# Adding the identity to the chain's matrices one tick sooner, ahead of the output's copy and the late preparations

## The chip, the cores and the metric

One Trainium2 chip, one core. The time is device microseconds of one execution of the whole program; lower is better.

## What is computed

The reference has three stages: a linear-attention recurrence over 768 time steps, a mixture of four attention experts, and a mixer of tokens and channels. The change touches the first stage only:

```python
for t in range(S):                       # S = 768, for 4 x 8 heads of width D = 40
    y[:, :, t] = einsum('bhd,bhde->bhe', rt, state)
    Sa = einsum('bhde,bhe->bhd', state, at)
    state_decay = state * wt[:, :, None, :] - einsum('bhd,bhe->bhde', Sa, bt)
    state = state_decay + einsum('bhd,bhe->bhde', vt, kt)
```

The kernel works it out in chunks of 32 steps. The effect of a chunk on the state is one matrix, identity plus a low-rank part, and one added term.

## The kernel before, in words

**Tiling.** Up to three heads make a group of 120 rows (the last group of a block has two heads, 80 rows); there are 11 groups (`UB`). 128 time steps make a block; there are 6 blocks. A unit is one group in one block, 66 in all, block after block, so a unit's predecessor in time is 11 units earlier. 

**Ticks.** All engines run the same loop over ticks `k`, as a hand-written software pipeline. In tick k the unit k is turned and scored (names `turn`, `scores`, masks `lmat`, `rvmat`), the unit k-1 is solved (`values`, `solve`, `turn_solved`, `moves`), the unit k-2 walks its state through its four chunks (`advance` on TensorE, L516; `advanced` on VectorE, L746), and the unit k-3 is put out (`reads`, `outputs`, copy `ystage`, L807). The recurrence takes some 520 us of the trace from tick 0 on; the two other stages follow behind a barrier.

**The chain.** TensorE's `moves(k-1)` (L499 to L506) is nearly the last work of tick k: it writes, for each of four chunks, the low-rank matrix into columns 0 to R of a bank of the PSUM tile `cbank`, and the added term into columns 128 on. Behind it in tick k come only `outputs(k-3)` (L567, L571, L575). VectorE then writes `phi` = matrix plus identity for all four chunks with one instruction (L758, 120 x 480 elements), which it issues as the first work of the next tick. Then, for each chunk in turn, TensorE multiplies `phi` with the state (`advance`, two matmul passes, L516) and VectorE scales and masks the sum into the next state (`advanced`, L746). `advance(s, 0)` has the tile `carry` or `phi` in its names (cbank<-carry,phi); chunks 1 to 3 are cbank<-stt,phi.

**Order of the queues.** TensorE's order in a tick is: turn (L441, L442), turn of the corrections (L547), values (L471), advance 0, scores L (L459), the small products (L431), scores RV (L459), advance 1, solve (L481), advance 2, reads (L556), turned states (L528), advance 3, corrections (L539), turn of the solution (L489), moves, outputs. VectorE's order is: phi, advanced 0, mask `lmat`, advanced 1, mask `rvmat`, advanced 2 and 3, `prefix` scan, mask `rumat`, `suffix` scan, `nutk`, the rest of one preparation (L730, L731, L735), the copy `ystage`, and then any further preparations of this tick. A preparation of a unit is `prefix` (L714), `suffix` (L722), reciprocal, copy, and `scale` (L735). `prep_units(k)` gives one unit per tick, but three in ticks 0 to 3: 16 to 18, 19 to 21, 22 to 24, 25 to 27; the second and third of these are the late preparations behind `ystage`. Ticks up to 383 us have a preparation, later ones none. GpSimd works on each preparation (`scale_keys`, L359, L361); ScalarE masks its result (`mask_small`, L638) for the small products one tick later.

**Buffers and waits.** `phi` has two buffers by parity of the unit. Four PSUM banks `rot` go round among the other products; a product waits for the drain of the one four places before. In ticks with small products, scores RV follow four places behind scores L when there are three of them (ticks 0 to 4), so that they wait for the mask `lmat`. The semaphore `chain_full` counts TensorE's steps of the chain, `chain_free` VectorE's; `moves(n)` waits until all of unit n-1 is through, `advance(s, 0)` until `phi` is written:

```python
dve.wait_ge(chain_full, chain_base(s) + 1)          # VectorE: moves(s) are done
until(chain_free, chain_base(s) + 1 + c)            # TensorE, advance(s, c)
```

Of the kernel before, what the change touches and what calls it, by code (L numbers as in the profile page):

```python
# [21 lines left out]
CPB = P // C  # L22
# [5 lines left out]
RW = [D * n for n in HEADS]  # L28
# [12 lines left out]
def unit(n):  # L41

    return n // UB, n % UB
# [16 lines left out]
def prep_units(k):  # L60

    late = {-3: (11, 16), 0: (16, 19), 1: (19, 22), 2: (22, 25), 3: (25, 28)}
    if k in late:
        return range(*late[k])
    n = k + LEAD + 4
    return range(n, n + 1) if 0 <= n < UB or 28 <= n < NUNIT else range(0)
# [16 lines left out]
def recurrence(nc, sems, em1, em2, rz, wz, vn, consts, x_dram, tri_dram, inv_dram, wqkvg, shared):  # L83

    cmask_d, bd_d, hm_d, id_d, ones_d, eye_d = consts
    ident, xin, wraw, x_in, wraw_in = shared
# [3 lines left out]
    def live(n):  # L90
        return 0 <= n < NUNIT
# [3 lines left out]
    for k in ticks:  # L95
        a, m, s, y = k, k - 1, k - 2, k - 3
# [9 lines left out]
    def chain_base(n):  # L106

        return 5 * n - max(0, n - LASTB)
# [4 lines left out]
    with ExitStack() as ctx:  # L113
# [33 lines left out]
        phi = sb("phi", [P, 2, CPB, 3 * D])  # L147
# [10 lines left out]
        cbank = ctx.enter_context(nc.psum_tensor("cbank", [P, CPB, 512], F32))  # L158
# [13 lines left out]
        chain_full, chain_free = sem("chain_full"), sem("chain_free")  # L172
# [33 lines left out]
        def _(sp):  # L206
# [71 lines left out]
            for k in ticks:  # L278
# [41 lines left out]
                if live(y):  # L320
                    u, g = unit(y)
                    R = RW[g]
                    sp.wait_ge(free_v, v_pos["Y", y] + 1)
                    sp.dma_start(x_dram[u * P:(u + 1) * P, RMAX * g:RMAX * g + R], ystage[:, y % 3, 0:R])\
                      .then_inc(y_out[y % 3], 16)
# [19 lines left out]
        def _(pool):  # L345
# [5 lines left out]
            def scale_keys(n):  # L351
                u, g = unit(n)
                R, q, i = RW[g], n // PER, n % PER
                if i == 0:
# [337 lines left out]
        @block.vector  # L692
        def _(dve):
            v = nc.vector
            dve.wait_ge(ones_in, 16)

            def got(step):
                dve.wait_ge(full, pos[step] + 1)
                return rot[pos[step] % RING]

            def masked(dst, step, nh):

                o = got(step)[:, 0:nh * C].rearrange("p (j t) -> p j t", t=C)
                to = [P, nh, CPB, C]
                m = cmask[:, :].rearrange("p (c t) -> p c t", t=C)
                v.tensor_tensor(dst.rearrange("p j (c t) -> p j c t", t=C), o.unsqueeze(2).to_broadcast(to),  # L706
                                m.unsqueeze(1).to_broadcast(to), ALU.mult).then_inc(free_v, 1)

            def prep_prefix(n):
                u, g = unit(n)  # L710
                R, q, i = RW[g], n // PER, n % PER
                if i == 0:
                    dve.wait_ge(wz_in[q % PW], (q // PW + 1) * 16)
                v.tensor_tensor_scan(prefix[0:R, n % 2, :], decay[0:R, q % PW, i * CC:(i + 1) * CC], ones_at[0:R, :], 0.0,  # L714
                                     ALU.mult, ALU.add).then_inc(prep_step, 1)

            def prep_suffix(n):
                u, g = unit(n)
                R, q, i = RW[g], n // PER, n % PER
                if n >= PX:  # L720
                    dve.wait_ge(scaled, n - PX + 1)
                v.tensor_tensor_scan(suffix[0:R, n % PX, ::-1], decay[0:R, q % PW, i * CC:(i + 1) * CC][:, ::-1],  # L722
                                     ones_at[0:R, ::-1], 0.0, ALU.mult, ALU.add)

            def prep_scale(n):
                u, g = unit(n)
                R = RW[g]
                pre = prefix[0:R, n % 2, :].rearrange("p (c w) -> p c w", w=CW)
                dve.wait_ge(prep_step, 2 * n + 1)
                v.reciprocal(rtotal[0:R, n % 2, :], pre[:, :, C]).then_inc(prep_step, 1)  # L730
                v.tensor_copy(total[0:R, u, g, :], pre[:, :, C])  # L731
                if n >= PS:
                    dve.wait_ge(free_a, a_pos["TR", n - PS] + 1)
                dve.wait_ge(prep_step, 2 * n + 2)
                v.tensor_tensor(scale[0:R, n % PS, :].rearrange("p (c w) -> p c w", w=C), pre[:, :, 0:C],  # L735
                                rtotal[0:R, n % 2, :].unsqueeze(2).to_broadcast([R, CPB, C]), ALU.mult).then_inc(scanned, 1)

            def advanced(s, c):
                if c >= steps_of(s):
                    return  # L740
                u, g = unit(s)
                R = RW[g]
                to = (u * CPB + c + 1) // CPB
                dve.wait_ge(chain_full, chain_base(s) + 2 + c)
                dve.wait_ge(scanned, to * UB + g + 1)
                v.scalar_tensor_tensor(state(s, c + 1), cbank[0:R, c, P:P + R], total[0:R, to, g, (c + 1) % CPB:(c + 1) % CPB + 1],  # L746
                                       bd[0:R, 0:R], ALU.mult, ALU.mult).then_inc(chain_free, 1)

            inv_done = 0
            for k in range(FIRST, NUNIT + 3):  # L750
                a, s, y, n = k, k - 2, k - 3, next(iter(prep_units(k)), -1)
                if k == 0:
                    dve.wait_ge(consts_in, 3 * 16)
                if live(s):
                    u, g = unit(s)
                    R = RW[g]
                    dve.wait_ge(chain_full, chain_base(s) + 1)
                    v.tensor_tensor(phi[0:R, s % 2, :, 0:R], cbank[0:R, :, 0:R],  # L758
                                    ident[0:R, 0:R].unsqueeze(1).to_broadcast([R, CPB, R]), ALU.add).then_inc(chain_free, 1)
                    advanced(s, 0)  # L760
                if live(a):
                    u, g = unit(a)
                    masked(lmat[:, a % 2, 0:HEADS[g], :], ("L", a), HEADS[g])
                for t in INV_STEPS if k == INV0 else []:
                    if t == C - 1:
                        dve.wait_ge(mats_in, (len(TG) + 1) * 16)
                    w = C - t
                    prod = outer[:, 0:t * w].rearrange("p (s x) -> p s x", x=w)
                    inv_done += 1
                    v.tensor_tensor(prod, mats[:, 0:t, t:t + 1].to_broadcast([P, t, w]),  # L770
                                    invs[:, t:t + 1, t:C].to_broadcast([P, t, w]), ALU.mult).then_inc(inv_step_v, 1)
                    dve.wait_ge(inv_step_v, inv_done)
                    tgt = invs[:, 0:t, t:C]
                    inv_done += 1
                    v.tensor_tensor(tgt, tgt, prod, ALU.subtract).then_inc(inv_step_v, 1)
                    dve.wait_ge(inv_step_v, inv_done)
                    if t == 1:
                        dve.sem_inc(inverted, 1)
                if live(s):
                    advanced(s, 1)  # L780
                if live(a):
                    u, g = unit(a)
                    masked(rvmat[:, a % RING, 0:HEADS[g], :], ("RV", a), HEADS[g])
                if live(s):
                    advanced(s, 2)
                    advanced(s, 3)
                if live(n):
                    prep_prefix(n)
                if live(y):
                    u, g = unit(y)  # L790
                    masked(rumat[:, y % 2, 0:HEADS[g], :], ("RU", y), HEADS[g])
                if live(n):
                    prep_suffix(n)
                if live(s):
                    u, g = unit(s)
                    R = RW[g]
                    v.tensor_tensor(nutk[:, s % 2, 0:R], got(("U", s))[:, 0:R], nwu[:, s % 2, 1, 0:R], ALU.add)\
                     .then_inc(free_v, 1)
                if live(n):
                    prep_scale(n)  # L800
                if live(y):
                    u, g = unit(y)
                    R = RW[g]
                    o = own_heads(got(("Y", y)), HEADS[g])
                    if y >= 3:
                        dve.wait_ge(y_out[y % 3], y // 3 * 16)
                    v.tensor_tensor(ystage[:, y % 3, 0:R].rearrange("p (j x) -> p j x", x=D), o,  # L807
                                    scalet[:, y % (RING + 1), 0:R].rearrange("p (j x) -> p j x", x=D), ALU.mult).then_inc(free_v, 1)
                for x in prep_units(k)[1:]:
                    prep_prefix(x)  # L810
                    prep_suffix(x)
                    prep_scale(x)
# [862 lines left out]
```

## Time and profile before

| | us |
|---|---|
| median of 3 runs | 1246.15 (1245.80 to 1246.78) |
| the profiled execution's own time | 1243.43 |
| its span, first to last instruction | 1241.6 |
| TensorE (PE) busy | 1131.3 (91%) |
| VectorE (DVE) busy | 645.8 (52%) |
| ScalarE (ACT) busy | 471.3 (38%) |
| GpSimd (POOL) busy | 341.8 (28%) |
| mean granted TensorE clock | 0.981 |

All times in the rows are microseconds from the start of the span. PE is TensorE's matmuls, PEld its weight loads, which run ahead of the matmuls. "Idle before" is how long an engine stood still before a group, and the arrow names what ended it.

### The profile page before, as it was taken

To read this page: it belongs to the slowest core of one execution; us is meant where nothing else is said; L and a number is where in the kernel's file an instruction comes from. 1 tells how busy PE (TensorE), PEld (TensorE's weight loads), DVE (VectorE), ACT (ScalarE), POOL (GpSimd) and SP (SyncE) were. 2 spreads that over 40 slices of the span, in tenths; PEclk is the share of its full clock that TensorE was granted. 3 is DMA by queue.
4 is the path that set the end of the run, shared out by engine and by line. 5 is a ranking of instruction groups with operands and counts; after the bars stand their busy time and mean duration, and the time that the engine had idled before them with its cause. 6 is when DMAs were issued, how large, how long until landed. Compare 5 with 4: busy or idle time off the path is not lost.

```text
span 1241.6 us, 29701 instructions
## 1 busy us (share of the span) xinstructions
PE 1131.3 (91%) x11950; PEld 979.7 (79%) x11950; DVE 645.8 (52%) x1756; ACT 471.3 (38%) x1380; POOL 341.8 (28%) x576
## 2 busy tenths in 40 slices
PE   2189999999999999996877999998999999999998
PEld 1167888888888888884766798997989979889898
DVE  8966666667665554553664344433455434454111
ACT  6143444444444332323554334333344333443211
POOL 6248648459386282100360000000000000000000
PEclk9989999999999999997889999999999999999999
DMA  8454363453643512222231000001000010000000
GB/s 191 135 137 109 85 175 84 117 147 84 161 111 83 132 50 79 55 83 61 73 120 39 1 1 12 12 2 49 1 11 12 1 50 1 11 12 1 12 12 22
DMA packets 101117, 78.65 MB, mean 63 GB/s; under 512 B 68109, under 2 KB 92677, under 8 KB 100981
## 3 DMA queue, kind: packets, MB, share of 16 engines
q1 hardware_dynamic: 100980, 76.76, 23.2%
q8 instruction: 95, 1.56, 0.5%
q14 instruction: 42, 0.34, 0.1%
HBM read 62.58 MB, written 14.16 MB: 62 GB/s over the span
## 4 chain that ended last, share of the span: by engine, by line
PE 43%; DVE 5%; ACT 4%; issue 1%; DMA 0%; SPq 0%; ACTq 0%; DVEq 0%
PE bank L1051 23%; PE ybank L1051 10%; PE bank L1212 3%; PE bank L1197 2%; DVE mx L1512 2%; PE sbank L1186 1%; ACT probs L1368 1%; PE sbank L1187 1%; PE ybank L1288 1%; DVE h L1531 1%; ACT h L1375 1%; DVE on L1525 1%; ACT qks L1351 1%; PE bank L1225 1%; PE sbank L1189 0%
## 5 line engine op out<-in xcount | busy, mean ns | idle before, releaser
L1051 PE MATMUL bank<-us,wc 128*128 128x256 f32 x1152 | 151.6, 284 | 0.0
L1051 PE MATMUL ybank<-wc,h 128*128 128x320 f32 x864 | 144.5, 314 | 0.0
L1051 PEld LDWEIGHTS bank<-us,wc 128*128 128x128 f32 x1152 | 142.8, 189 | 1.6 <-issue 0.5
L1531 DVE SCALAR_TENSOR_TENSOR h<-bank,h 128x512 fp32r<-128x512 f32 x72 | 49.8, 691 | 179.3 <-ACT h L1375 179.3
L1111 POOL CAST qks<-qks 64x384 fp32r<-64x384 f32 x24 | 12.1, 503 | 443.6 <-ACT qks L1351 443.1
L1051 PEld LDWEIGHTS ybank<-wc,h 128*128 128x128 f32 x864 | 129.0, 189 | 0.2
L1368 ACT ACTIVATE probs<-sbank,nm 128x128 f32<-128x128 f32 (+5 forms) x84 | 53.3, 635 | 127.5 <-DVE nm L1513 127.5
L746 DVE SCALAR_TENSOR_TENSOR stt<-cbank,total,bd 120x120 f32<-120x120 f32 (+1 forms) x198 | 67.0, 339 | 58.0 <-PE cbank L516 47.8
L387 POOL TENSOR_TENSOR invs<-invs,outer 128x31 f32<-128x31 f32 (+15 forms) x155 | 85.9, 554 | 12.1
L382 POOL TENSOR_TENSOR outer<-mats,invs 128x31 f32<-128x31 f32 (+15 forms) x155 | 80.5, 519 | 19.0 <-DMA invs<-in_eye 9.6
L348 POOL TENSOR_TENSOR amask<-pack,hm 120x384 f32<-120x384 f32 (+1 forms) x66 | 54.5, 827 | 110.8 <-PE rot L459 110.6
L1375 ACT ACTIVATE h<-bank 128x512 fp32r<-128x512 f32 x72 | 43.0, 597 | 107.5 <-PE bank L1051 105.8
L516 PE MATMUL cbank<-stt,phi 120*120 120x120 f32 (+1 forms) x374 | 79.3, 294 | 1.6 <-DVE stt L746 1.2
L807 DVE TENSOR_TENSOR ystage<-rot,scalet 128x120 f32<-128x120 f32 (+1 forms) x66 | 18.4, 279 | 107.2 <-PE rot L575 107.2
L359 POOL TENSOR_TENSOR pack<-pack,suffix 120x256 f32<-120x256 f32 (+1 forms) x66 | 47.1, 713 | 97.6 <-DVE scale L735 71.4
L1051 PE MATMUL bank<-xts,wqkv 128*128 128x384 f32 x256 | 56.7, 366 | 16.1 <-DVE xts L1468 12.5
L648 ACT ACTIVATE alv<-rot 128x120 f32<-128x120 f32 (+1 forms) x66 | 17.6, 266 | 137.2 <-PE rot L442 137.2
L431 PE MATMUL rot<-amaskn,pack 120*32 120x96 f32 (+1 forms) x528 | 25.4, 282 | 43.7 <-DVE rvmat L706 19.7
L638 ACT ACTIVATE amaskn<-pack,hm 120x128 f32<-120x128 f32 x192 | 61.8, 391 | 8.7 <-POOL pack L361 8.7
L516 PEld LDWEIGHTS cbank<-stt,phi 120*120 120x120 f32 (+1 forms) x374 | 53.0, 181 | 13.1 <-DVE stt L746 6.7
L1051 PEld LDWEIGHTS bank<-xts,wqkv 128*128 128x128 f32 x256 | 47.1, 203 | 19.2 <-DVE xts L1468 14.0
L1512 DVE TENSOR_REDUCE mx<-sbank 128x1 f32<-128x128 f32 (+5 forms) x84 | 52.0, 619 | 19.1 <-PE sbank L1189 18.3
(155 smaller groups left out, 2669.8 us busy)
## 6 DMA issues: line engine op xcount, KB each, us to landing
pack<-in_em SPq DMA_DIRECT2D x17, 720.0 KB, 6.5
rmask<-in_rz SPq DMA_DIRECT2D x60, 180.0 KB, 2.6
pack<-in_em SPq DMA_DIRECT2D x60, 120.0 KB, 2.2
decay<-in_wz SPq DMA_DIRECT2D x17, 255.0 KB, 4.3
vtok<-in_vn SPq DMA_DIRECT2D x6, 640.0 KB, 5.5
probs<-x_scratch SPq DMA_DIRECT2D x4, 960.0 KB, 5.4
out<-yst SPq DMA_DIRECT2D x24, 160.0 KB, 1.9
x_scratch<-ystage SPq DMA_DIRECT2D x60, 60.0 KB, 1.6
```

The lines of the kernel that those rows point to most:

```text
L348: return nc.gpsimd.tensor_tensor(dst, src.unsqueeze(1).to_broadcast([R, nh, P]), hm[0:R, 0:nh].unsqueeze(2).to_broadcast([R, nh, P]), ALU. ...
L359: nc.gpsimd.tensor_tensor(kx, kx, suf.unsqueeze(1).to_broadcast([R, 2, CPB, C]), ALU.mult)
L382: nc.gpsimd.tensor_tensor(prod, mats[:, 0:t, t:t + 1].to_broadcast([P, t, w]), invs[:, t:t + 1, t:C].to_broadcast([P, t, w]), ALU.mult).th ...
L387: nc.gpsimd.tensor_tensor(tgt, tgt, prod, ALU.subtract).then_inc(inv_step, 1)
L516: mm(cbank[0:R, c, P:P + R], phi[0:R, s % 2, c, 0:R], state(s, c), start=False, stop=True, skip_group_check=True).then_inc(chain_full, 1)
L638: last = cp(amaskn[0:R, f % PF, j, :], pack1[0:R, f // PER % P1, f % PER, AVEC, :], ACT.Copy, scale=hm[0:R, j:j + 1])
L746: v.scalar_tensor_tensor(state(s, c + 1), cbank[0:R, c, P:P + R], total[0:R, to, g, (c + 1) % CPB:(c + 1) % CPB + 1], bd[0:R, 0:R], ALU.mu ...
L1051: m = nc.tensor.matmul(o, l, rr, start=first and n == 0, stop=last and n == len(pairs) - 1)
L1368: cp(prob[:, n % 2, 0:w], score_bank(a, n)[:, 0:w], ACT.Exp, bias=nm[:, n % 2, :], scale=SCORE_SCALE, accum_out=sums[:, n % 8:n % 8 + 1]). ...
L1375: cp(h2[:, i % 3, 0, :, :], o, ACT.Relu).then_inc(free_a, 1)
L1512: then(v.reduce_max(mx[:, n % 2, :], score_bank(a, n)[:, 0:w], AX.X))
L1531: v.scalar_tensor_tensor(h2[:, i % 3, 1, :, :], o, 0.0, f(h2[:, i % 3, 0, :, :]), ALU.max, ALU.subtract)\
```

## The change

VectorE's instruction that writes `phi` moves from the head of the tick after `moves` to the end of the same tick, ahead of the copy `ystage` and of the late preparations. It now stands behind the tick's first preparation (`prep_scale(n)`) where there is one, behind `nutk` where there is none, and its wait for `moves` moves with it. `advanced(s, 0)` becomes the first work of a tick. No other engine's program changes.

```diff
             for k in range(FIRST, NUNIT + 3):
-                a, s, y, n = k, k - 2, k - 3, next(iter(prep_units(k)), -1)
+                a, m_, s, y, n = k, k - 1, k - 2, k - 3, next(iter(prep_units(k)), -1)
...
                 if live(s):
-                    u, g = unit(s)
-                    R = RW[g]
-                    dve.wait_ge(chain_full, chain_base(s) + 1)
-                    v.tensor_tensor(phi[0:R, s % 2, :, 0:R], cbank[0:R, :, 0:R],
-                                    ident[0:R, 0:R].unsqueeze(1).to_broadcast([R, CPB, R]), ALU.add).then_inc(chain_free, 1)
                     advanced(s, 0)
...
                 if live(n):
                     prep_scale(n)
+                if live(m_):
+                    u, g = unit(m_)
+                    R = RW[g]
+                    dve.wait_ge(chain_full, chain_base(m_) + 1)
+                    v.tensor_tensor(phi[0:R, m_ % 2, :, 0:R], cbank[0:R, :, 0:R],
+                                    ident[0:R, 0:R].unsqueeze(1).to_broadcast([R, CPB, R]), ALU.add).then_inc(chain_free, 1)
                 if live(y):
```

## Rows read from the trace of the kernel before

**Rows 1.** Busy time by stretch: PE, PEld, DVE, ACT, POOL, then clock, DMA, GB/s.

```profile
155.00:186.00 31.00, 31.00 (x488) 25.90 (x489) 21.70 (x67) 14.22 (x51) 13.92 (x27) 1.00 0.69 174
```

**Rows 2.** Who waited for the tile phi: weight loads, total us, times.

```profile
  PEld cbank L516: 7.9, 10
```

**Rows 3.** Timeline of an ordinary tick: start, duration, engine, line, instruction.

```profile
101.49 0.39 PE L506 MATMUL cbank<-nwu,kbc 32*120 32x120 f32 x8
...
103.83 0.28 DVE L807 TENSOR_TENSOR ystage<-rot,scalet 128x120 f32<-128x120 f32 x1 [1.03 <-PE rot L575]
...
104.02 0.65 DVE L758 TENSOR_TENSOR phi<-cbank,ident 120x480 f32<-120x480 f32 x1
...
104.04 0.75 PEld L471 LDWEIGHTS rot<-vtok,lmat 128*128 128x128 f32 x6
...
104.72 0.28 PEld L516 LDWEIGHTS cbank<-carry,phi 120*120 120x120 f32 x2
```

**Rows 4.** Timeline, weight loads of two other ticks, at 142 and at 172.

```profile
142.48 0.75 PEld L471 LDWEIGHTS rot<-vtok,lmat 128*128 128x128 f32 x6
...
143.30 0.28 PEld L516 LDWEIGHTS cbank<-carry,phi 120*120 120x120 f32 x2
...
171.93 0.75 PEld L471 LDWEIGHTS rot<-vtok,lmat 128*128 128x128 f32 x6
...
172.60 0.29 PEld L516 LDWEIGHTS cbank<-carry,phi 120*120 120x120 f32 x2
```

**Rows 5.** Timeline of the tick at 309, where VectorE comes late.

```profile
310.41 0.28 PEld L516 LDWEIGHTS cbank<-carry,phi 120*120 120x120 f32 x2 [0.36 <-DVE phi L758]
```

**Rows 6.** Timeline of ticks 1 and 2: late preparations of units 20 and 21.

```profile
64.99 0.43 DVE L714 TENSOR_TENSOR_SCAN prefix<-decay,ones_at 120x136 f32<-120x136 f32 x1
...
67.10 0.62 PE L506 MATMUL cbank<-nwu,kbc 32*120 32x120 f32 x8
...
68.19 0.64 DVE L758 TENSOR_TENSOR phi<-cbank,ident 120x480 f32<-120x480 f32 x1
...
70.43 0.34 DVE L746 SCALAR_TENSOR_TENSOR stt<-cbank,total,bd 120x120 f32<-120x120 f32 x1 [1.59 <-PE cbank L516]
...
71.55 0.16 PEld L459 LDWEIGHTS rot<-rmask,pack 120*32 120x32 f32 x8
```

**Rows 7.** The suffix scan of all preparations: ns min/median/max.

```profile
L722 DVE TENSOR_TENSOR_SCAN suffix<-decay,ones_at x66: 406/462/1639, 5.4 to 382.9; 120x136 f32<-120x136 f32 x60, 80x136 f32<-80x136 f32 x6
```

**Rows 8.** Timeline of ticks 2 and 3: late preparations of units 23 and 24.

```profile
79.59 0.28 PEld L516 LDWEIGHTS cbank<-carry,phi 120*120 120x120 f32 x2 [2.78 <-DVE phi L758]
...
80.10 0.34 DVE L746 SCALAR_TENSOR_TENSOR stt<-cbank,total,bd 120x120 f32<-120x120 f32 x1 [0.56 <-PE cbank L516]
...
81.04 0.16 PEld L459 LDWEIGHTS rot<-rmask,pack 120*32 120x32 f32 x8 [0.40 <-DVE lmat L706]
```

**Rows 9.** Timeline of ticks 3 and 4: late preparations of units 26 and 27.

```profile
94.21 0.28 DVE L735 TENSOR_TENSOR scale<-prefix,rtotal 120x128 f32<-120x128 f32 x1
...
95.11 0.28 PEld L516 LDWEIGHTS cbank<-carry,phi 120*120 120x120 f32 x2 [2.48 <-DVE phi L758]
...
95.68 0.34 DVE L746 SCALAR_TENSOR_TENSOR stt<-cbank,total,bd 120x120 f32<-120x120 f32 x1 [0.62 <-PE cbank L516]
...
96.80 0.25 PEld L459 LDWEIGHTS rot<-rmask,pack 120*32 120x32 f32 x8
```

**Rows 10.** Timeline of the last two ticks in which a state advances.

```profile
563.84 0.28 PEld L516 LDWEIGHTS cbank<-carry,phi 120*120 120x120 f32 x2 [0.57 <-DVE phi L758]
...
572.18 0.22 PEld L516 LDWEIGHTS cbank<-carry,phi 80*80 80x80 f32 x2 [0.90 <-DVE phi L758]
```

**Rows 11.** Busy time by stretch, columns as in Rows 1: ticks 2 and 3, and the slow-clock stretches.

```profile
72.00:81.60 9.60, 6.64 (x104) 5.23 (x105) 7.41 (x23) 5.07 (x20) 4.53 (x7) 1.00 0.56 128
81.60:91.80 10.20, 10.20 (x82) 8.25 (x82) 3.79 (x14) 3.84 (x12) 1.35 (x5) 0.51 0.39 116
...
566.30:569.70 3.40, 3.40 (x53) 2.08 (x45) 1.02 (x3) 0.84 (x2) 0.00 (x0) 0.52 0.00 0
```

## The prediction

> **What bounds the kernel now.** I read the busy time by stretch first. In a stretch of ordinary ticks TensorE shows 31.00 of 31 us busy at the full clock, VectorE 21.70 [rows 1]: the recurrence runs at TensorE's pace, and VectorE's work counts only where TensorE waits for it. The list of who waits for `phi` names ten waits of weight loads, 7.9 us together [rows 2]. The timeline says where they are: 2.78 and 2.48 us at ticks 3 and 4 [rows 8, 9], 0.57 and 0.90 us in the last two ticks of the chain [rows 10], 0.36 us at 310 [rows 5]; the other five are small.
>
> The list hides something, since it leaves out waits too short to count. In the ordinary tick [rows 3] `moves` end at 101.88, VectorE waits 1.03 us for the output and copies it at 103.83, and `phi` runs from 104.02 to 104.67. Advance 0 loads its weights at 104.72, 0.05 us after `phi`. So `phi` gates it, though the weight loads of `values` (104.04) cover nearly all of it. I went through the ticks whose advance 0 stands from 104.72 to 556.46, 61 of them, for the distance from the first load of `values` to that of advance 0. In 45 it is 0.68 or 0.69; in ten, where `phi` ended early, 0.67 (171.93 to 172.60); in five, 0.82 (142.48 to 143.30), because the unit turned there has two heads and TensorE arrives sooner [rows 3, 4]; the tick at 310 is the 61st. 0.67 us is what TensorE needs by itself.
>
> **The change, part by part.** Nothing is added or removed; one instruction of 0.65 us and its wait change places on VectorE. No DMA and no other queue moves.
>
> *Ordinary ticks.* `phi` can start when `moves` are done, 101.9 in [rows 3], into VectorE's wait for the output; the copy still starts when the output is there. If VectorE comes too late for that, the copy is 0.65 us later, and its bank is wanted only by scores L behind advance 0. Gain: 45 times 0.015 (0.68 or 0.69 less 0.67), 0.7 us; five times 0.15, 0.75 us; at 310 VectorE is late with its preparation, so that `phi` can only take the copy's place, and of the 0.36 us [rows 5] I take 0.2. Sum 1.6 us. What follows advance 0 hangs on it or is TensorE's own, so I let it all count. Bounds: 0, if a later wait in each tick takes it back, and 1.9.
>
> *Ticks 1 and 2: a loss.* VectorE now does units 20 and 21 from 64.99 to 68.19, then `phi` [rows 6]. After, the wait for `moves`, which end at 67.72, stands ahead of both. VectorE idles from 65.07, writes `phi` from 67.76 to 68.40, and then needs up to 3.20 us for the two: until 71.6. Drain 0 of tick 2 started at 70.43 after waiting 1.59 us, so it is 1.2 us late; mask `lmat` follows it, and scores RV need that bank. RV was loaded at 71.55 and comes at 72.45 at worst, 0.9 us late. The shortest scan in the trace takes 0.41 us against 0.86 in these two preparations [rows 7]; with one scan at that price the loss is 0.45. I take 0.6, between the two: GpSimd has by then finished unit 19, so that the first of them may run alone.
>
> The Trainium skill, SBUF — State Buffer, section "Who interferes with whom", says that a VectorE instruction with two SBUF inputs contends with GpSimd's reads, and one with at most one SBUF input outside the 2-port modes does not. By that rule the scans may shorten where GpSimd is idle and the moved `phi` (one input in PSUM) cannot be stretched; if both preparations ran alone, the loss would vanish, and the sum would be 0.6 us better. I keep the middle, as the scans' lengths stand in rows and GpSimd's position after the change does not.
>
> *Ticks 2 to 4: two gains, each smaller than the stall it removes.* At tick 3 TensorE waits 2.78 us for `phi`, because units 23 and 24 are prepared ahead of it [rows 8]. After, `phi` is written before them and advance 0 does not wait. But VectorE must still do both preparations before drain 0, and `lmat` behind it gates scores RV. So the stall goes to RV. VectorE saves only its own idle time between `phi` and drain 0: 0.56 us plus the hand-over, 0.6 us (RV from 81.04 to 80.45, before the shift of the tick ahead). At tick 4 [rows 9] the preparations end at 94.49; drain 0 can start at 94.4 instead of 95.68, `lmat` follows without the wait for scores L, and RV, now at 96.80, can be loaded at 95.3: 1.5 us. Bound from below: 1.27, the drain's own shift. Ticks 1 to 4 together: 0.6 + 1.5 - 0.6 = 1.5 us, between 0.9 and 2.1.
>
> *The end of the chain.* In the last two such ticks nothing covers `phi`: advance 0 waits 0.57 and 0.90 us [rows 10], and what follows is a ladder of product and drain, at whose end the next stages start behind a barrier. After, `phi` is written during the outputs. All of it counts: 1.5 us; matmuls beginning a little behind their loads could make it 1.1.
>
> *Sum.* 1.6 + 1.5 + 1.5 = 4.6, rounded to 4.5 us. The durations come from the profiled execution (1243.43 us, span 1241.6), which the change would take to 1238.9. The median of the runs is 2.7 us above it; I carry the difference over: 1246.15 - 4.5 = **1241.7 us**. 0.2%, about what a measurement of this kernel can tell from no change, is 2.5 us.
>
> **The rivals.**
>
> *The clock comes back (1238.8 us).* TensorE's granted clock was 0.51 from 81.6 to 91.8, after the 2.8 us stall, and 0.52 from 566.3 to 569.7, after the waits of the last ticks [rows 11]: the lower of its two levels, 1.2 GHz. If shorter stalls keep the clock up in one of these, work of 3.4 us takes 1.7, and in the long one up to 5 us come back; I price it at 3 us beyond the forecast. For: the waits at the end get shorter by 1.5 us. Against: at tick 3 the stall is only moved and split. The Trainium skill, TensorE: Matmul & The Clock Gate, Part 1, calls the low clock the default and says that activity releases it; the rows agree in direction.
>
> *Absorbed (1244.6 us).* The hundredths in ordinary ticks vanish in the next wait, and ticks 1 to 4 come to nothing; only the 1.5 us at the end stay. For: 31.00 of 31 us busy leaves no room in sight, and 0.015 us is at the resolution of the rows. Against: what follows advance 0 hangs on it.
>
> *Slower (1248.7 us).* The wait put ahead of units 20 and 21 makes a new stall of up to 0.9 us at 71.6, and the clock falls there, one stretch sooner. From 72.0 to 81.6 TensorE has 6.64 us of work at the full clock [rows 11]; at half of it that is 6.6 us more, of which the 2.6 us stall of tick 3 swallows up to 2.6: 5.3 in the middle. VectorE's head start then gains nothing in ticks 3 and 4, the rest of the recurrence 3.1 us, so about +2.5. It decides from the point at which the low clock starts before 75. For: the same kind of stall preceded the drop at 81.6. Against: the new stall is a third of that one.
>
> **How the numbers follow.** Forecast 0.62 (own range 1240.0 to 1243.6), clock comes back 0.10, absorbed 0.22, slower 0.06. The bounds of the terms give gains from 2.0 (0 + 0.9 + 1.1) to 5.5; the range runs from the clock rival to a little past the absorbed one, 1238.5 to 1245.3, and leaves out the slower one and the tails. Faster by over 0.2% takes the forecast but for its edge and the clock rival, 0.70; within 0.2% 0.24; slower 0.06.
>
> **What would show it.** In the profile after: `phi` starts 0.05 us behind the end of `moves`, ahead of the copy; 0.67 us from `values` to advance 0 in every ordinary tick; no wait for `phi` at ticks 3 and 4, but a wait of scores RV for `lmat` of about 1.5 us at tick 3, 0.5 to 0.9 at tick 2; advance 0 of the last two ticks without a wait. The last copy of the recurrence, at 578.91 before, ends 4 to 5 us sooner. Wrong if RV of tick 2 is later than 0.9 us, if the tick length stays to the hundredth, or if the clock's low stretches move.

## The result, and the profile after

| | before | after | |
|---|---|---|---|
| median, us | 1245.97 (6 runs) | 1237.05 (6 runs, 1231.03 to 1239.02) | ratio 0.9924, 95% interval 0.9901 to 0.9946 |
| second comparison, another chip | 1244.80 (27 runs) | 1236.30 (6 runs, 1229.51 to 1237.32) | ratio 0.9936, 0.9922 to 0.9949 |
| the profiled execution | 1243.43, span 1241.6, clock 0.981 | 1239.02, span 1237.2, clock 0.979 | 4.4 us less |

The change is 8.9 us faster by the medians and 4.4 us by the two profiled executions, of which the one after is the slowest of its six. That difference is the main thing to explain, since the forecast was 4.5: a comparison of the two profiles alone would have borne the forecast out, and by luck.

The parts of the profile that the forecast spoke of, in the profile after. First the tile phi (nanoseconds minimum, median, maximum, then what ended VectorE's waits for it):

```profile
L800 DVE TENSOR_TENSOR phi<-cbank,ident x66: 480/651/659, 67.9 to 565.0; 120x480 f32<-120x480 f32 x60, 80x320 f32<-80x320 f32 x6
its engine sat idle before it (us, times) until:
  PE cbank L506: 19.5, 28
who waited for it (us, times):
busy tenths in 40 slices 0000000000000000000000000000000000000000
```

Nobody waits for `phi` any more. VectorE now waits for `moves` instead, 19.5 us in all. Outside tick 2 no cost of it shows, because it waited for the outputs there before: its waits ahead of the copy `ystage` fell from 107.2 to 53.3 us. An ordinary tick in the timeline after, against [rows 3]:

```profile
101.81 0.51 PE L506 MATMUL cbank<-nwu,kbc 32*120 32x120 f32 x8
...
102.40 0.66 DVE L800 TENSOR_TENSOR phi<-cbank,ident 120x480 f32<-120x480 f32 x1 [0.28 <-PE cbank L506]
...
104.23 0.28 DVE L808 TENSOR_TENSOR ystage<-rot,scalet 128x120 f32<-128x120 f32 x1 [1.17 <-PE rot L575]
...
104.44 0.75 PEld L471 LDWEIGHTS rot<-vtok,lmat 128*128 128x128 f32 x6
...
105.11 0.29 PEld L516 LDWEIGHTS cbank<-carry,phi 120*120 120x120 f32 x2
```

From `values` to advance 0 it is 0.67 us, as foretold. But the tick in which the *solved* unit has two heads, so that `values` is four loads instead of six, was not in the forecast. The timeline before, at 150:

```profile
150.21 0.65 DVE L758 TENSOR_TENSOR phi<-cbank,ident 120x480 f32<-120x480 f32 x1
150.22 0.53 PEld L471 LDWEIGHTS rot<-vtok,lmat 128*128 128x128 f32 x4
...
150.91 0.29 PEld L516 LDWEIGHTS cbank<-carry,phi 120*120 120x120 f32 x2 [0.16 <-DVE phi L758]
```

and the same tick in the timeline after:

```profile
150.42 0.53 PEld L471 LDWEIGHTS rot<-vtok,lmat 128*128 128x128 f32 x4
...
150.87 0.29 PEld L516 LDWEIGHTS cbank<-carry,phi 120*120 120x120 f32 x2
```

0.69 us before, 0.45 after. Advance 0 of the last ordinary tick, in the timeline before and then after:

```profile
556.46 0.29 PEld L516 LDWEIGHTS cbank<-carry,phi 120*120 120x120 f32 x2
```

```profile
553.84 0.29 PEld L516 LDWEIGHTS cbank<-carry,phi 120*120 120x120 f32 x2
```

From 104.72 to 556.46 it is 451.74 us before, from 105.11 to 553.84 it is 448.73 after: the ordinary ticks give 3.0 us.

The early ticks in the timeline after, against [rows 6, 8, 9]:

```profile
64.93 0.29 DVE L735 TENSOR_TENSOR scale<-prefix,rtotal 120x128 f32<-120x128 f32 x1
...
67.94 0.66 DVE L800 TENSOR_TENSOR phi<-cbank,ident 120x480 f32<-120x480 f32 x1 [2.72 <-PE cbank L506]
...
68.52 0.43 DVE L714 TENSOR_TENSOR_SCAN prefix<-decay,ones_at 120x136 f32<-120x136 f32 x1
...
69.59 0.43 DVE L714 TENSOR_TENSOR_SCAN prefix<-decay,ones_at 80x136 f32<-80x136 f32 x1
...
71.20 0.33 DVE L746 SCALAR_TENSOR_TENSOR stt<-cbank,total,bd 120x120 f32<-120x120 f32 x1
...
72.04 0.16 PEld L459 LDWEIGHTS rot<-rmask,pack 120*32 120x32 f32 x8 [0.52 <-DVE lmat L706]
...
72.04 0.37 PE L459 MATMUL rot<-rmask,pack 120*32 120x96 f32 x8 [0.30 <-DVE lmat L706]
...
77.22 0.29 PEld L516 LDWEIGHTS cbank<-carry,phi 120*120 120x120 f32 x2
...
78.58 0.49 PEld L431 LDWEIGHTS rot<-amaskn,pack 120*32 120x32 f32 x24 [0.80 <-ACT scalet L650]
...
80.64 0.16 PEld L459 LDWEIGHTS rot<-rmask,pack 120*32 120x32 f32 x8 [1.57 <-DVE lmat L706]
...
95.19 0.20 PEld L459 LDWEIGHTS rot<-rmask,pack 120*32 120x32 f32 x8 [1.98 <-DVE lmat L706]
```

This trace runs 0.15 us behind the one before at the point where the change begins (`scale` at 64.93 against 64.78). With that taken off, scores RV come at 71.89 in tick 2 (71.55 before), at 80.49 in tick 3 (81.04) and at 95.04 in tick 4 (96.80). So the early ticks are 0.34 us behind, then 0.55 and 1.76 ahead. The stalls did not go: that of tick 3 went to ScalarE's drain (0.80 us) and to the mask `lmat` (1.57), and tick 4 waits 1.98 us for `lmat`.

The clock then took the gain back in this execution. Busy time by stretch of the profile after, with columns as in [rows 1], the clock third from the end:

```profile
81.60:91.80 10.20, 10.20 (x82) 8.25 (x81) 4.94 (x16) 4.25 (x14) 3.09 (x10) 0.50 0.33 108
...
95.20:102.00 6.80, 6.80 (x61) 5.14 (x65) 3.29 (x11) 1.97 (x6) 5.29 (x10) 0.50 0.65 167
560.60:574.00 13.40, 11.05 (x149) 8.42 (x148) 5.25 (x16) 2.48 (x8) 0.00 (x0) 1.00 0.05 15
```

Before, the second low stretch had all but ended at 98.6:

```profile
95.20:98.60 3.40, 3.40 (x48) 2.88 (x49) 1.37 (x4) 0.75 (x3) 3.32 (x7) 0.53 0.97 254
```

After, it lasts to 102.0, and advance 0 of the next tick stands at 105.11 against 104.72 [rows 3]. In the last ticks the low clock is gone up to 574 (1.00 against 0.52 in [rows 11]); from 574 to 580 it is 0.71. The last copy of the recurrence, in the timeline before and then after:

```profile
578.91 0.24 DVE L807 TENSOR_TENSOR ystage<-rot,scalet 128x80 f32<-128x80 f32 x1 [0.77 <-PE rot L575]
```

```profile
573.39 0.24 DVE L808 TENSOR_TENSOR ystage<-rot,scalet 128x80 f32<-128x80 f32 x1 [0.76 <-PE rot L575]
```

5.52 us, where the forecast named 4 to 5; 1.1 of these are lost again in the stages behind (from this copy to the end of the span 662.7 us before, 663.8 after), whose program the change does not touch.

### The profile page after: what moved, and what is told of

It is laid out like the page before. It is cut to its first block, busy times and chain, and to the rows that moved or that the text cites. A ratio compares the mean times of both kernels' runs of the same rounds, so it can differ in the third digit from the quotient of the medians.

```text
span 1237.2 us, 29701 instructions
## 1 busy us (share of the span) xinstructions
PE 1129.7 (91%) x11950; PEld 978.8 (79%) x11950; DVE 647.8 (52%) x1756; ACT 471.7 (38%) x1380; POOL 342.2 (28%) x576
## 4 chain that ended last, share of the span: by engine, by line
PE 43%; DVE 5%; ACT 4%; issue 1%; DMA 0%; SPq 0%; ACTq 0%; DVEq 0%
PE bank L1052 23%; PE ybank L1052 10%; PE bank L1213 3%; PE bank L1198 2%; DVE mx L1513 1%; PE sbank L1187 1%; ACT probs L1369 1%; PE sbank L1188 1%; PE ybank L1289 1%; DVE h L1532 1%; ACT h L1376 1%; DVE on L1526 1%; ACT qks L1352 1%; PE bank L1226 1%; PE sbank L1190 0%
## 5 line engine op out<-in xcount | busy, mean ns | idle before, releaser
L431 PE MATMUL rot<-amaskn,pack 120*32 120x96 f32 (+1 forms) x528 | 24.8, 275 | 44.2 <-DVE rvmat L706 19.5
L1478 DVE TENSOR_TENSOR qks<-bank,qks 64x384 fp32r<-64x384 f32 x64 | 35.5, 555 | 49.6 <-ACT qks L1352 41.8
```

## The experiments

**Two theories.** *Path:* the gain is the waits taken off TensorE's way, and the two medians differ for no deeper reason. *Clock:* on top of that, TensorE keeps its full clock for more of the time, in the changed early ticks or behind them. Each execution comes with its mean granted clock, so the two can be told apart. Over the 161 timed executions of the kernel before, the changed one and nine variants, a straight line with one slope and an offset for each kernel gives 0.96 us less for each 0.001 of mean clock. "At equal clock" is a kernel's line at 0.981, less that of the kernel before, with a standard error of 0.3 to 0.4 us (about 0.5 for the three variants of five or six executions); the mean clock is given to show what the rest is. The line by itself shows only that time and clock go together; e5_before_fill tests that the clock is the cause.

In the variants, `add_identity(n)` is the moved instruction with its wait, and `soon(n)` says for which units it stands in the new place:

```diff
                 if live(s):
+                    if not soon(s):
+                        add_identity(s)
                     advanced(s, 0)
...
-                if live(m_):
+                if live(m_) and soon(m_):
+                    add_identity(m_)
```

**e1_mid: the ordinary ticks alone**

```diff
+                return 3 <= n < 64
```

> The identity is added early only for units 3 to 63, the ordinary ticks; the first three units and the last two keep their old place. Path theory (what counts is the wait taken off TensorE's path in each tick): 2.8 to 3.2 us less than before, as the trace after shows 3.0 us less between advance 0 at 104.72 and at 556.46 (451.74 against 448.73 us). Clock theory (the median moved more than the path explains because TensorE's granted clock is higher in more stretches, at the start or behind the recurrence): 3 us as well, unless the shift in time alone moves the clock's low stretches, in which case the runs scatter over several us and the mean clock moves with the time. My forecast's own term was 1.6 us; it falls if the gain is over 2.4.

Measured: 1241.52 us, ratio 0.9976 (0.9964 to 0.9988); at equal clock -3.0 us, mean clock 0.9802 (before 0.9801). Both theories' 3 us came, and the forecast's term of 1.6 falls.

**e2_start: the first three units alone**

```diff
+                return n < 3
```

> The identity is added early only for units 0 to 2 (ticks 1 to 3, with the late preparations). Path theory: 1.0 to 1.5 us less than before. Clock theory: a median gain well above 1.5 us, 3 to 5, with a higher mean clock and a wide scatter, as the stalls that precede the low clock at 81.6 are smaller. If the loss in tick 2 (0.5 to 0.6 us) and a longer low clock weigh more, 0 or slower.

Measured: 1241.37 us, ratio 0.9963 (0.9945 to 0.9981), from 1233.74 to 1245.12; at equal clock -1.9 us, mean clock 0.9831. The wide scatter and the higher clock are what the clock theory said: of a gain of 4.7 us between the means, 2.8 go with the clock. The path's 1.9 is a little over its 1.0 to 1.5 and near the 1.76 of the trace.

**e3_end: the last two units alone**

```diff
+                return n >= 64
```

> The identity is added early only for the last two units. Path theory: 1.5 us less than before, by the waits of 0.57 and 0.90 us. Clock theory: 2.5 to 3 us, since the low clock of 3.4 us in the last ticks also goes; in the trace after, the stretch from advance 0 of unit 64 to that of unit 65 is 6.03 us against 8.34.

Measured: 1241.98 us, ratio 0.9979 (0.9965 to 0.9992); at equal clock -1.5 us, mean clock 0.9811. The path's 1.5 is there; about 0.9 us more by the clock.

**e4_after_again: the whole change on the same chip**

> The changed kernel as it is, to see its scatter against the parts on the same chip. If the parts add up: the sum of the three parts' gains, 7 to 9 us. If the clock makes up the rest in combination only, this is 2 us or more above that sum. Mean clock and time of each run should fall on one line, about 0.8 us for each 0.001 of the clock.

Measured: 1236.30 us. With the first six executions, at equal clock -5.5 us, mean clock 0.9837 (ten of the twelve from 0.979 to 0.985, two at 0.989). The parts add up to 6.4 at equal clock, with an error of some 0.7 on the difference, so they do not help each other there. Their medians' gains are 3.3, 3.4 and 2.8, together 9.5, against 8.5 for the whole. Its profiled execution, the fastest (1229.51 us), shows what the clock is worth. Waits in its timeline, then its stretches:

```profile
71.97 0.14 PEld L459 LDWEIGHTS rot<-rmask,pack 120*32 120x32 f32 x5 [1.19 <-DVE lmat L706]
...
78.51 0.56 PEld L431 LDWEIGHTS rot<-amaskn,pack 120*32 120x32 f32 x24 [0.80 <-ACT scalet L650]
...
80.57 0.16 PEld L459 LDWEIGHTS rot<-rmask,pack 120*32 120x32 f32 x8 [1.50 <-DVE lmat L706]
...
96.97 0.29 PEld L516 LDWEIGHTS cbank<-carry,phi 120*120 120x120 f32 x2
```

```profile
72.00:81.60 9.60, 7.55 (x117) 5.92 (x117) 7.29 (x24) 4.99 (x19) 5.35 (x9) 1.00 0.63 133
81.60:91.80 10.20, 9.01 (x144) 7.37 (x143) 7.65 (x28) 5.75 (x21) 2.35 (x8) 1.00 0.69 194
91.80:100.00 8.20, 8.20 (x126) 6.80 (x119) 5.99 (x16) 3.58 (x13) 7.65 (x15) 1.00 0.75 185
```

It is the same kernel with nearly the same waits in tick 3 (0.80 and 1.50 us) and a longer one in tick 2 (1.19 us against 0.52), but the clock stays at 1.00, and the advance 0 that stood at 105.11 stands at 96.97. Whether the low clock comes differs from execution to execution; in the two profiles it is worth 8.1 us.

**e5_before_fill: the kernel before, its waits left alone, TensorE kept at work in them**

```diff
-                for j in range(HEADS[g]):
+                for _ in range(1 + (4 if m_ in (2, 3) else 0)):
+                    for j in range(HEADS[g]):
```

> The kernel before, with its waits for the identity left where they are; TensorE repeats the products L471 of ticks 3 and 4 four times more (24 more matmul passes of 0.11 us each, the same data into the same bank, ahead of their hand-over), so that it works through most of the 2.6 us in which it stood waiting for phi. Nothing on the path gets shorter. Clock theory (the early stalls bring the low clock, which costs several us in the start): 3 to 7 us less than before, with a mean clock of 0.984 or more, though no wait is removed. Path theory: no change, or up to 2 us more, since the repeats cost time where they run at the low clock.

Measured: 1238.11 us, ratio 0.9956 (0.9941 to 0.9972), mean clock 0.9864; at equal clock +0.1 us. This is the run that decides whether the clock in the early ticks costs time. Nothing was taken from the path (in its profile `phi` of tick 3 ends at 78.55 and advance 0 loads at 78.59, right behind it, as before), 48 matmul passes were added, and the kernel is 6.6 us faster by the medians (3.5 to 7.3 by the interval of the ratio). That is more than the path theory's "no change" allows. The stretches of its profile:

```profile
72.00:81.60 9.60, 9.23 (x128) 7.84 (x127) 7.51 (x24) 5.10 (x20) 4.52 (x7) 1.00 0.59 134
81.60:91.80 10.20, 10.01 (x149) 8.58 (x148) 6.42 (x24) 5.51 (x20) 2.73 (x9) 1.00 0.70 214
```

TensorE is busy for 9.23 of the 9.60 us in which it had 6.64 [rows 11], and the clock that was 0.51 after that is 1.00. The Trainium skill, TensorE: Matmul & The Clock Gate, Part 1, calls the low clock the state at rest and says that activity releases it; this run agrees.

**e6_after_fill: the changed kernel, TensorE kept at work in its remaining waits**

```diff
-                for c in range(CPB):
+                for _ in range(1 + {18: 3, 21: 7, 24: 6}.get(f, 0)):
+                    for c in range(CPB):
...
-                for c in range(CPB):
+                for _ in range(1 + (3 if which == "L" and a in (3, 4) else 0)):
+                    for c in range(CPB):
```

> The changed kernel with TensorE kept at work in the waits that it still has: scores L of ticks 3 and 4 are repeated three times, the last small product of ticks 2, 3 and 4 three, seven and six times, same data. Clock theory: nearly every run becomes like the fastest ones of the changed kernel, 1229.5 to 1232 us, clock 0.988 to 0.990, and the scatter shrinks. Path theory: 1236 to 1238 us as the changed kernel, or 1 us more.

Measured: 1232.46 us (1230.32 to 1234.61), ratio 0.9907 (0.9882 to 0.9932), mean clock 0.9873; at equal clock -5.3 us, as the changed kernel. The scatter halved, 4.3 us against 8.0 of the changed kernel's first six. The median is a little above what was expected.

**e7_pair_ticks: twelve of the 61 ordinary units**

```diff
+                return 3 <= n < 64 and n % 11 in (8, 9)
```

> Of the ordinary units 3 to 63 only the 12 next to a two-head unit (n % 11 of 8 or 9) get the identity early, the rest keeps its place. In the traces the distance from the values' first load to that of advance 0 falls there from 0.82 to 0.67 (five ticks), from 0.69 to 0.44 (five ticks, which my forecast missed) and by 0.4 at 310; everywhere else by 0.015. So at equal clock 2.2 to 2.4 us less than before, of the 3.1 that e1_mid showed. If the hundredths of the other ticks weigh more than the trace says, it is under 1.5 us.

Measured: 1239.31 us, ratio 0.9958 (0.9938 to 0.9979); at equal clock -2.1 us, mean clock 0.9832. A fifth of the units carries two thirds of e1_mid's 3.0. Its mean clock is higher than that of the kernel before, by as much as in e2_start, although its first ticks are untouched. Why, I can't say; the part at equal clock is what counts here. It also means that a higher mean clock in ten or twelve executions does not by itself show that the early ticks brought it, in e2_start or in the changed kernel.

**e8_from1, e9_from1: all units but the first**

```diff
+                return n >= 1
```

> The change for all units but the first, so that units 20 and 21 are prepared ahead of the wait for moves(0), as before. Scores RV of tick 2 are loaded 0.3 to 0.4 us sooner than in the changed kernel (its wait for lmat of 0.30 us as TensorE's row has it goes), and the stall of tick 3 is as there: 1.3 to 1.5 us before scores RV. My forecast put the loss of tick 2 at 0.6 us; it falls if this gives under 0.4.

> As e8_from1, now timed: the change for all units but the first. Path theory: 0.3 us less than the changed kernel at equal clock, not to be told apart by the median. Clock theory: with one stall fewer in the early ticks (none in tick 2), more of its runs keep the clock, so the mean clock lies above the changed kernel's 0.984 and the median 1 to 3 us below its 1236 to 1237.

In the timeline of e8_from1, scores RV of tick 2 stand where they do in [rows 6], to 0.02 us, less an offset of 0.18 us (unit 20's scan stands at 64.81, before at 64.99):

```profile
71.35 0.16 PEld L459 LDWEIGHTS rot<-rmask,pack 120*32 120x32 f32 x8 [0.34 <-DVE lmat L706]
```

So the loss in tick 2 of the changed kernel is 0.34 us, and leaving unit 0 alone saves it. The one execution of e8_from1 took 1230.14 us at a mean clock of 0.989. Timed, e9_from1 took 1236.34 us (1230.63 to 1238.02), ratio 0.9928 (0.9905 to 0.9952), mean clock 0.9832: at equal clock 0.6 us below the changed kernel, by the median not to be told from it. The clock theory's hope that one stall fewer keeps the clock more often did not come true. Its profiled execution (1236.56 us, clock 0.982) lies next to the medians of the changed kernel. The stretch of the early ticks in it, and then in the kernel before:

```profile
72.00:106.00 34.00, 29.99 (x349) 24.03 (x348) 20.22 (x64) 13.90 (x51) 17.77 (x34) 0.75 0.54 138
```

```profile
72.00:106.00 34.00, 28.75 (x348) 23.36 (x349) 20.53 (x63) 14.09 (x52) 17.22 (x33) 0.80 0.51 132
```

In this execution the low clock of the early ticks did not get less. The same stretch is at 0.75 in the first profile of the changed kernel, at 1.00 in the fastest, and at 0.95 in that of e8_from1.

**e10_from1_fill: e9_from1 with the filler of e6 in ticks 3 and 4**

```diff
+                for _ in range(1 + {21: 7, 24: 6}.get(f, 0)):
```

> e9_from1 with TensorE kept at work in the two waits that are left (scores L of ticks 3 and 4 three times more, the last small product of these ticks seven and six times more). Both theories together: at or 0.5 us below e6_after_fill, 1231.5 to 1232.5 us, and the fastest of all; mean clock 0.987 or more. If it isn't below e9_from1, the filler only helps where tick 2 stalls as well.

Measured: 1231.73 us (1229.15 to 1231.82), ratio 0.9891 (0.9867 to 0.9914), mean clock 0.9870; at equal clock -7.0 us. It is the fastest of all, 13.5 us below the kernel before, by the medians of the same chip; its lead over e6_after_fill (0.7 us) is within the scatter.

**e11_before_fill3: the kernel before, filler in tick 3 only**

```diff
+                for _ in range(1 + (4 if m_ == 2 else 0)):
```

> The kernel before with the repeats in tick 3 only; the wait of 2.3 to 2.6 us in tick 4 stays as it is. If it is the stall of tick 3 that costs the clock (it stands right before the fall at 81.6), most of e5_before_fill's 6 us are there: 1239 to 1241 us, clock 0.983 to 0.985. If either stall alone brings the low clock, it is 1242 to 1244 us, nearer to the kernel before.

Measured: 1242.43 us, ratio 0.9987 (0.9972 to 1.0001), mean clock 0.9816. The interval takes in no change, and at equal clock it is -0.2 us: nearer to the kernel before. The stretches of its profile:

```profile
81.60:91.80 10.20, 8.14 (x126) 6.76 (x122) 6.92 (x25) 4.97 (x18) 1.83 (x7) 0.98 0.60 168
91.80:100.00 8.20, 8.20 (x86) 5.75 (x78) 3.96 (x12) 2.75 (x9) 7.60 (x15) 0.50 0.65 173
```

With tick 3 filled the clock stays through 91.8 (0.98 against 0.51), and then falls to 0.50 behind the stall of tick 4, which was left. In the kernel before it had fallen behind that of tick 3 alone, so in these two profiles each stall was followed by the low clock. A run with only tick 4 filled was not made.

## Why the prediction was wrong, step by step

The direction and the places were right, the size was not: 8.9 us came where 4.5 were forecast, and 1237.05 lies 1.45 us below the range. Two steps failed. By the line through all executions, the 8.9 us are 5.5 at equal clock, where the sum had 4.6, and 3.5 of clock, where it had nothing.

**The term for the clock, put at nothing.** "The clock comes back" was given a chance of 0.10 and 3 us beyond the forecast, and was left out of the sum. Mean clock went from 0.9801 to 0.9837, which at 0.96 us for each 0.001 is 3.5 us. The argument against it ("at tick 3 the stall is only moved and split") took for granted that a split stall does the same to the clock as a whole one. The profiled execution bore that out, and so did the one of e9_from1; the fastest one did not. And a single profile of before could not show that the early low clock costs about as much as everything that the change takes off the path: e5 gained 6.6 us with the path left as it was, against 5.5. Where the clock came back in the median execution is open. The rival named the early ticks and the last ones. In the early ticks it came back in the fastest execution only, of the two profiled. The profiles after and of e9_from1 have the early stretch (72 to 106 us) at 0.75 where the kernel before has 0.80; that of e2_start has 0.85, but so has that of e1_mid, whose early ticks are unchanged. And e7_pair_ticks shows that a higher mean clock can come without any change there.

**The ordinary ticks, 1.6 us, which measured 3.0.** The step compared every distance with 0.67 us. Five of the ticks it counted at 0.68 or 0.69 have only four weight loads in `values`, need 0.44 or 0.45, and gained 0.24 each, 1.2 us in all. The rows had a sign of it: these are the five further waits for `phi` in [rows 2], 0.16 us each (150.91 above is one), which the prediction passed over as small. At 310, 0.2 was taken of 0.36, and 0.38 came: from 1.11 to 0.73. The rest is as forecast: 0.01 to 0.02 in the others, 0.15 in five. Together that is the 3.0 us of the timeline, and e1_mid gave 3.0 at equal clock: the hundredths are not absorbed.

**Ticks 1 to 4, 1.5 us.** 1.76 in the trace up to scores RV of tick 4, 1.9 in e2_start at equal clock. The loss in tick 2 was put at 0.6 and is 0.34, since the preparation of unit 20 ran alone: 1.07 us from its scan to that of unit 21 (68.52 to 69.59), where it took 1.61 before (64.99 to 66.60). The Trainium skill, SBUF — State Buffer, "Who interferes with whom", says that a VectorE instruction with two SBUF inputs contends with a GpSimd instruction that reads SBUF; the trace agrees: unit 20's `suffix` scan took 0.42 us with GpSimd idle, unit 21's 0.86 beside its work. The moved `phi`, with one input in PSUM, was not stretched: 651 ns in the median, 647 before. Where the stalls went (to `lmat`) was as forecast: 1.57 us in tick 3 for "about 1.5"; in tick 2, 0.52 us by the weight loads and 0.30 by the matmuls, for "0.5 to 0.9".

**The end of the chain, 1.5 us.** Advance 0 of both ticks waits for nothing, and e3_end gave 1.5 at equal clock. In the profiled pair it looks like more (8.34 us between the two before, 6.03 after), because the low clock of 3.4 us is gone too.

**The slower rival** named the stall in tick 2 as what would bring the low clock sooner. The stall is there (0.30 us in TensorE's row, 1.19 us in the weight loads of the fastest execution), and the kernel's mean clock rose all the same. Its sum was off by a little, too: 5.3 less 3.1 is 2.2 us, not 2.5.

## What to carry to other kernels

When a wait stands ahead of the tensor engine in an otherwise dense stretch, price two things: the wait, and the stretch at half clock that may follow it. In this kernel the second was about as large as the first: filling two waits gained 6.6 us, taking the waits for `phi` off the path 5.5. To tell them apart, leave the wait alone and repeat harmless matmuls in it: if the time falls, it was the clock. An instruction whose input is long ready should be queued where its engine idles, ahead of work that comes later anyway; look for its gating also where the profile counts a small wait or none, by the distance between neighbours in ticks of every shape. And take the mean clock and the time of several executions of each kernel before reading one profile of each.

## What I had not expected of the hardware

The kernel before, with 48 matmul passes more and nothing less, is 6.6 us faster (1238.11 against 1244.73). And the same program, with waits of 0.80 and some 1.5 us in tick 3 both times, had the clock at 0.50 for 10.2 us and again for 6.8 in one execution and at 1.00 throughout these ticks in another, 8.1 us apart at the same advance 0. The execution that kept the clock had the longer wait in tick 2. So one profile of each kernel does not show what their medians do. What else than the waits decides it in a given execution stays open.
